# Low weights ahead of the second gather, first rows turned block by block, third list inside the second expert's products

## The edit

On GpSimd the low parts of all of the first slot's weights go ahead of the second gather, and the first slot's rows are no longer split there. The first slot's rows are turned block by block, each block behind its own gather's semaphore; ScalarE makes their high part and VectorE their low part from the same bank. The second list runs one step earlier, and its fifth judging stands ahead of the first low part. The third list's ties, ranks and numbers go between the second expert's products, and the fourth and fifth lists come back in two stages to the steady order.

```diff
@@ scalar
-                rows(0, c)
+                eng.wait_ge(g_t, c + 1)
+                eng.activation(xs_hi[:, c, 0:CAP], ps[:, (6, 4, 5)[c], 0:CAP], ACT.Copy).then_inc(g_full, 1)
@@ gpsimd
-                weights(s, LOOK)
-                weights(s, LOOK + 1)
+                ahead = FT if s == 0 else LOOK + 2
+                for f in range(LOOK, ahead):
+                    weights(s, f)
                 if s + 1 < E2:
                     gather(s + 1, [(p_tk, 2 * s + 1)])
-                for f in range(LOOK + 2, FT):
+                for f in range(ahead, FT):
                     weights(s, f)
...
             gather(0, [(x2_out, OUT2)])
-            weights(0, 1)
-            for c in range(KC):
-                rows(0, c)
-            for f in range(2, LOOK):
+            for f in range(1, LOOK):
                 weights(0, f)
@@ vector
+            def first_rows(c):
+
+                eng.wait_ge(g_full, c + 1)
+                eng.tensor_tensor(xs_lo[:, c, 0:CAP], ps[:, (6, 4, 5)[c], 0:CAP], xs_hi[:, c, 0:CAP].bitcast(fp32), ALU.subtract).then_inc(g_lo, 1)
...
                 low_part(s - 1, 5)
+                if s == 2:
+                    low_part(s - 1, 6)
                 judge(s + 1, 5)
                 close(s + 1)
-                low_part(s - 1, 6)
+                low_part(s - 1, 7 if s == 2 else 6)
...
             find(1, 4)
+            for c in range(KC):
+                first_rows(c)
+            judge(1, 4)
             low_part(0, 0)
-            judge(1, 4)
             find(1, 5)
...
-                low_part(s - 1, 7)
+                if s > 2:
+                    low_part(s - 1, 7)
@@ tensor
-            for t in range(3):
+            for t in range(4):
                 counts(1, t)
                 narrowed(1, t)
-            for c in range(KC):
-                gathered(0, c)
+            for b in range(QB):
+                eng.wait_ge(g_one[b], 16)
+                for c in range(KC):
+                    t = eng.transpose(ps[:, (6, 4, 5)[c], b * P:(b + 1) * P], xg[:, b, c * P:(c + 1) * P], ident)
+                    if b == QB - 1:
+                        t.then_inc(g_t, 1)
 
             products(0, 0, 2)
-            counts(1, 3)
+            counts(1, 4)
...
-            products(0, 18, 28)
+            products(0, 15, 25)
             numbers(1)
...
+            products(1, 0, 2)
             ties(2)
+            products(1, 2, 8)
             ranks(2)
-            with eng.Fori(2, E2 - 2) as s:
+            products(1, 8, 18)
+            numbers(2)
+            at_part = 18
+            for t in range(STEPS - 1):
+                in_count, in_flags = STEADY[t]
+                products(1, at_part, at_part + in_count)
+                counts(3, t)
+                products(1, at_part + in_count, at_part + in_count + in_flags)
+                narrowed(3, t)
+                at_part += in_count + in_flags
+            products(1, at_part, TURNED)
+            gathered(2, 0)
+            gathered(2, 1)
+            products(1, TURNED, TURNED + 1)
+            counts(3, STEPS - 1)
+            products(1, TURNED + 1, TURNED + 2)
+            narrowed(3, STEPS - 1)
+            products(1, TURNED + 2, TURNED + KC)
+            gathered(2, 2)
+            products(1, TURNED + KC, TURNED + KC + 2)
+            ties(3)
+            products(1, TURNED + KC + 2, 2 * FT * KC)
+
+            products(2, 0, 2)
+            ranks(3)
+            products(2, 2, 13)
+            numbers(3)
+            at_part = steps(3, 13)
+            products(2, at_part, TURNED)
+            gathered(3, 0)
+            gathered(3, 1)
+            ties(4)
+            products(2, TURNED, TURNED + KC)
+            gathered(3, 2)
+            products(2, TURNED + KC, TURNED + KC + 3)
+            ranks(4)
+            products(2, TURNED + KC + 3, 2 * FT * KC)
+
+            with eng.Fori(4, E2 - 2) as s:
                 around(s)
```

More of the change, by code:

```diff
@@ L267, in layered_mixture_kernel @@
         g_in = sem("g_in")
+        g_one = [sem(f"g_one{b}") for b in range(QB)]
         g_t = sem("g_t")
@@ L572, in gather @@
                     eng.indirect_dma_start(out=xg[:, b, :], out_offset=None, in_=x2_rows,
-                                           in_offset=bass.IndirectOffsetOnAxis(ap=idx[:, s, b:b + 1], axis=0)).then_inc(g_in, 16)
+                                           in_offset=bass.IndirectOffsetOnAxis(ap=idx[:, s, b:b + 1], axis=0)).then_inc(g_one[b] if s == 0 else g_in, 16)
             def rows(s, c):
@@ L1347, in gathered @@
                 if c == 0:
-                    eng.wait_ge(g_in, s * (16 * QB) + 16 * QB)
+                    eng.wait_ge(g_in, s * (16 * QB))
                 eng.wait_ge(m_lo, s * FT + (c + 1))
@@ L1360, in up_part @@
                     eng.wait_ge(g_full, s * KC + max(c + 1, 2))
-                    eng.wait_ge(g_lo, s * KC + (c + 1))
+                    eng.wait_ge(g_lo, s * KC + max(c + 1, 2))
                 m = three(ps[:, 4 + f % SLOTS, 0:CAP], w_hi[:, f, c * P:(c + 1) * P], w_lo[:, f, c * P:(c + 1) * P],
@@ L1421, in _ @@
             late_down(58, TD * FT)
-            for t in range(3):
+            for t in range(4):
                 counts(1, t)
                 narrowed(1, t)
-            for c in range(KC):
-                gathered(0, c)
+            for b in range(QB):
[4 more added lines that the diff above has]
+                        t.then_inc(g_t, 1)
             products(0, 0, 2)
-            counts(1, 3)
+            counts(1, 4)
             products(0, 2, 3)
-            narrowed(1, 3)
+            narrowed(1, 4)
             products(0, 3, 5)
-            counts(1, 4)
+            counts(1, 5)
             products(0, 5, 6)
[L1435 to L1438, removed]
             narrowed(1, 5)
-            products(0, 9, 13)
+            products(0, 6, 10)
             ties(1)
-            products(0, 13, 18)
+            products(0, 10, 15)
             ranks(1)
-            products(0, 18, 28)
+            products(0, 15, 25)
             numbers(1)
-            products(0, 28, 30)
+            products(0, 25, 28)
             counts(2, 0)
-            products(0, 30, 31)
+            products(0, 28, 29)
             narrowed(2, 0)
-            products(0, 31, 33)
+            products(0, 29, 33)
             counts(2, 1)
@@ L1477, in _, with steps @@
             STEADY = [(3, 1), (3, 1), (2, 1), (4, 1), (2, 1), (3, 1)]
[L1479 to L1483, removed]
+            def steps(s, at_part):
                 for t in range(STEPS):
@@ L1490, in around @@
                     at_part += in_count + in_flags
+                return at_part
+            def around(s):
+                products(s - 1, 0, 10)
+                numbers(s)
+                at_part = steps(s, 10)
                 products(s - 1, at_part, TURNED - 1)
```

## The computation

```python
def _moe2_ref(x, w_gate, w1, w2):
    cap = N // E                      # 384
    flat = (x @ w_gate).flatten()
    order = np.argsort(-flat)
    ...
    for idx in order:                 # greedy: best pairs first
        tok, e = int(idx) // E, int(idx) % E
        if assigned[tok] >= 0 or counts[e] >= cap:
            continue
        assigned[tok] = e
        counts[e] += 1
        ...
    for e in range(E):
        mask = assigned == e
        h = np.maximum(x[mask] @ w1[e], 0.0)
        out[mask] = h @ w2[e]
```

## The kernel as it stood

| | |
|---|---|
| time, median of 3 | 1247.98 us (1247.76 to 1251.57) |
| the profiled execution's own time | 1250.98 us |
| its span | 1249.2 us |
| TensorE matmul busy | 1184.3 us (95%) |
| VectorE busy | 603.3 us (48%) |
| GpSimd busy | 361.8 us (29%) |
| mean granted TensorE clock | 0.978 |
| share of the chain that ended last | PE 81%, DVE 9%, issue 5%, POOL 3% |

### One profiled run, no edit

The page is one execution under the profiler, slowest core; times in us unless marked ns, Lnnn a source line. Parts: engine busy times, 40 slices in busy tenths (PEclk is TensorE's granted clock), DMA queues, the critical chain, the costliest instruction groups (busy, mean ns, idle before and its releaser), DMA issues.

```text
span 1249.2 us, 22921 instructions
## 1 busy us (share of the span) xinstructions
PE 1184.3 (95%) x8662; PEld 1061.9 (85%) x8662; DVE 603.3 (48%) x1612; ACT 305.2 (24%) x669; POOL 361.8 (29%) x286
## 2 busy tenths in 40 slices
PE   4788999999999999999999999999998789999997
PEld 3666999999899999999999999998786678888997
DVE  8999221222322222224444287877563566665511
ACT  5676111111111111111111111112102123333552
POOL 5676300004300001700000520000005346666884
PEclk9999999999999999999999999999996789999999
DMA  7776100001100000300000100000031333343531
GB/s 268 251 269 241 52 0 0 0 0 50 51 0 0 0 0 0 114 0 13 13 12 0 31 20 25 25 25 26 1 128 45 121 110 102 124 132 97 170 102 38
DMA packets 29709, 82.93 MB, mean 66 GB/s; under 512 B 3936, under 2 KB 8416, under 8 KB 29664
## 3 DMA queue, kind: packets, MB, share of 16 engines
q1 hardware_dynamic: 26592, 72.89, 17.5%
q0 software_dynamic: 3072, 9.44, 2.3%
HBM read 72.88 MB, written 9.44 MB: 66 GB/s over the span
## 4 chain that ended last, share of the span: by engine, by line
PE 81%; DVE 9%; issue 5%; POOL 3%; ACT 1%; DMA 0%; DVEq 0%; ACTq 0%; POOLq 0%
PE ps L1183 26%; PE ps L1185 25%; PE ps L1184 25%; PE ps L1304 2%; POOL w_lo L566 1%; DVE ks L662 1%; DVE att L695 1%; DVE rs L667 1%; DVE own L685 1%; DVE st L677 1%; DVE xs L703 1%; POOL xg L572 1%; PE ps L1318 1%; PE ps L1251 1%; PE ps L1352 0%
## 5 line engine op out<-in xcount | busy, mean ns | idle before, releaser
L746 DVE SCALAR_TENSOR_TENSOR h_lo<-ps,h_hi 128x512 fp32r<-128x512 f32 x176 | 121.6, 692 | 403.5 <-ACT h_hi L429 403.0
L1183 PE MATMUL ps<-w_hi,h_hi 128*128 128x384 f32 x904 | 310.4, 343 | 1.6 <-DVE h_lo L746 1.5
L1185 PE MATMUL ps<-w_hi,h_lo 128*128 128x384 f32 x904 | 304.8, 337 | 0.0
L1183 PE MATMUL ps<-xs,w_hi 128*128 (+2 forms) x768 | 297.3, 387 | 7.9 <-POOL w_lo L566 6.4
L1184 PE MATMUL ps<-w_lo,h_hi 128*128 128x384 f32 x904 | 304.2, 337 | 0.0
L1185 PE MATMUL ps<-xs,w_lo 128*128 (+2 forms) x768 | 294.5, 383 | 0.0
L1184 PE MATMUL ps<-xs,w_hi 128*128 (+2 forms) x768 | 294.2, 383 | 0.0
L429 ACT ACTIVATE h_hi<-ps 128x512 fp32r<-128x512 f32 x176 | 105.5, 600 | 626.2 <-PE ps L1185 626.2
L566 POOL TENSOR_TENSOR w_lo<-w_raw,w_hi 128x768 fp32r<-128x768 f32 x64 | 116.1, 1836 | 260.6 <-ACT w_hi L449 260.3
L499 POOL TENSOR_TENSOR w_hi<-w_raw,zero_t 128x768 fp32r<-128x768 f32 x28 | 41.1, 1468 | 510.3 <-PE ps L1185 510.3
L1183 PEld LDWEIGHTS ps<-w_hi,h_hi 128*128 128x128 f32 x904 | 170.5, 189 | 8.7 <-issue 1.9
(11 more groups left out here) (176 smaller groups left out, 1071.2 us busy)
## 6 DMA issues: line engine op xcount, KB each, us to landing
w_raw<-experts SPq DMA_DIRECT2D x96, 384.0 KB, 3.1
rkv<-rkv_tok SPq DMA_DIRECT2D x24, 576.0 KB, 4.4
rk<-rk_t SPq DMA_DIRECT2D x24, 512.0 KB, 3.5
x_rows<-x_tok SPq DMA_DIRECT2D x4, 768.0 KB, 3.5
gate_two<-w_gate_rows SPq DMA_DIRECT2D x4, 384.0 KB, 3.2
w_raw<-w_gate_rows SPq DMA_DIRECT2D x8, 192.0 KB, 2.3
x_rows<-x_tok SPq DMA_DIRECT2D x8, 192.0 KB, 2.1
xg<-x_rows,idx POOLq DMA_INDIRECT x24, 3.2
```

What stands on the lines that cost most here:

```text
L746: eng.scalar_tensor_tensor(out=h_lo[:, f % SLOTS, :], in0=ps[:, 4 + f % SLOTS, :], scalar=0.0, in1=h_hi[:, f % SLOTS, :].bitcast(fp32), op ...
L1183: eng.matmul(out, a_hi, b_hi_, start=first, stop=False)
L1185: return eng.matmul(out, a_lo, b_hi_, start=False, stop=last)
```

## Forecast, written ahead of the run

The prediction took TensorE, busy or waiting on a neighbour with each pause also costing clock, to set the pace. Its terms, 10 + 1 - 5, made 6 us less, passing to the end: 1242 us, range 1233 to 1249.

## Measured

Run time stayed within half a per cent, up by 0.25%.

The changed kernel takes 1251.76 us, median of 20 runs (1249.22 to 1255.39), beside 1248.10 us for the kernel before, median of 20 runs taken with it. The ratio is 1.0025 with a 95% interval of 1.0014 to 1.0037: slower by a quarter of a per cent, small but clear of the noise (3.1 us by the ratio, 3.7 us by the two medians).

What follows compares the result with a forecast made beforehand.

Steps and rivals of the forecast that it cites:

- the low weights: First expert: splitting the last two low weight tiles ahead of the second gather removes TensorE's 6.4 us wait and some 4 us of half speed: about 10 us.
- the pause ahead of the second expert: Pause of about 4.5 us, now filled with products, returns as some 4 us at the ninth part; gain 0 to 3 us.
- new waits at the later lists: Third and fourth lists come later than in the steady order, so rows' transposes wait for VectorE's low parts: 4 to 5 us.
- change the first products by under 1 us net: First expert: turning rows by blocks, low part on VectorE, and one list step in the gather wait: under 1 us net.
- The other side: New waits of 2 to 4 us each drop the clock, some 3 us each; three eat the gain: 1251 us; slower 0.12.

## Looking back

### Why the prediction was wrong

The forecast was 1242 us, range 1233 to 1249: 10 us less for the low weights, some 1 us less for the pause ahead of the second expert, 5 us more for new waits at the later lists. The kernel took 1251.76 us, beside 1248.10 us before.

**The main cause.** The change is one gain and two losses. Splitting all of the first expert's low weights ahead of the second gather gives some 11 us: that part alone took 1239.14 us (ratio 0.9911). The other changes to the first stage take 7.2 us of it back (first stage changed, the rest as before: 1246.31 us), and the new order of the second and third experts' products takes 6.6 us more (5.6 us when it is the only change). Both losses are TensorE standing for VectorE, whose fixed queue has steps of the token lists and low parts of the hidden layer in an order that no longer fits the order in which TensorE asks: 3.40 us for the one-hots of the second list in the first stage, and 4.44 us for a low part in the second, with half clock behind both. Moving low parts in VectorE's queue, with nothing else touched, brings the changed kernel to 1243.16 us (three of them later in the first stage) or to 1242.33 us (three of them earlier in the second stage). The two moves were not run together.

**Right: the low weights are worth about 10 us.** The forecast took 6.4 us of wait and some 4 us of half clock; measured alone it was some 11 us. In the changed kernel too the wait for GpSimd is gone. The error was to carry this price over into a kernel in which the same stretch had been reordered.

**Wrong, and the step that failed: "change the first products by under 1 us net".** The forecast put the rest of the first stage's changes (rows turned block by block, one list step taken into the wait for the gather) at under 1 us; they cost 7.2 us. The second list's steps come three product parts sooner on TensorE, and the forecast counted only work that moves, not who could follow. VectorE could not: low parts stand in its queue ahead of the list's next step, and the first of those below wait for products that TensorE makes at half clock (0.50 and 0.61 in the windows from 950 to 970 us). The timeline of the changed kernel shows the queue (idle time before an instruction and its cause in brackets):

```profile
960.93 0.56 DVE L879 SCALAR_TENSOR_TENSOR h_lo<-ps,h_hi 128x384 fp32r<-128x384 f32 x1 [3.06 <-ACT h_hi L465]
961.40 0.14 DVE L948 TENSOR_SCALAR_CACHE_REDUCE okays<-ps 32x8 bf16<-32x8 f32 x1
961.62 0.18 PE L1323 MATMUL ps<-minus,units 128*128 128x1 bf16 x1 [1.25 <-DVE okays L948]
...
966.03 0.56 DVE L879 SCALAR_TENSOR_TENSOR h_lo<-ps,h_hi 128x384 fp32r<-128x384 f32 x1 [2.12 <-ACT h_hi L465]
...
970.42 0.56 DVE L879 SCALAR_TENSOR_TENSOR h_lo<-ps,h_hi 128x384 fp32r<-128x384 f32 x1 [0.71 <-ACT h_hi L465]
...
971.63 1.45 DVE L901 TENSOR_SCALAR upper_key<-bits 128x24 f32<-128x24 int16 x1
...
977.45 1.21 DVE L918 TENSOR_TENSOR onehot<-ps,cb 128x1024 bf16<-128x1024 f32 x1
...
974.98 0.34 PE L1195 MATMUL ps<-xs,w_lo 128*128 128x384 f32 x1
978.72 0.80 PE L1352 MATMUL ps<-rhs,onehot 128*128 128x6 bf16 x24 [3.40 <-DVE onehot L918]
979.38 0.67 PE L1193 MATMUL ps<-xs,w_hi 128*128 128x384 f32 x1
979.85 0.52 PE L1194 MATMUL ps<-xs,w_hi 128*128 128x384 f32 x1
```

VectorE idles 3.06, 2.12 and 0.71 us in front of low parts while the judging, the new keys and the list's removal stand behind them; TensorE waits 1.25 us for that judging. In the kernel before, where TensorE came to the same steps later, VectorE stood 0, 0.16 and 0 us in front of the same three:

```profile
962.39 0.55 DVE L879 SCALAR_TENSOR_TENSOR h_lo<-ps,h_hi 128x384 fp32r<-128x384 f32 x1
...
967.94 0.56 DVE L879 SCALAR_TENSOR_TENSOR h_lo<-ps,h_hi 128x384 fp32r<-128x384 f32 x1 [0.16 <-DVE eids L957]
...
971.54 0.53 DVE L879 SCALAR_TENSOR_TENSOR h_lo<-ps,h_hi 128x384 fp32r<-128x384 f32 x1
```

So TensorE asks for the one-hots sooner and gets them no sooner. Counted from the GpSimd instruction ahead of the first gather (941.33 us here, 942.57 us before), it asks at 34.0 us instead of 35.1, and VectorE ends them at 37.3 us instead of 35.9. With three low parts moved later in the queue they end at 32.4 us; full clock also came back 4 us sooner in that trace. Not all of the delay is the queue: 1.27 us of it is one small VectorE instruction of the list (971.63, `upper_key`) that took 1.45 us beside a GpSimd split instead of 0.18 us (last section). How much of the 7.2 us belongs to each was not measured apart.

The one-hots end at 978.66 us, TensorE has waited 3.40 us for them, and its next products take 0.67 and 0.52 us, where the last one ahead of the wait took 0.34: the clock is back at its lower level (1.2 of 2.4 GHz), and it stays there until about 988 us, nine us at half speed. So the change exchanged one pause with half clock behind it for another one. Which low part stands ahead of which step could have been counted beforehand, at TensorE's speed of that stretch; the forecast made such a count for the second expert's stage, and not for the first.

The gain and the two losses do not add up for each trace: the half clock behind a pause is a large part of each, and the first stage, with the same program, took 59.4, 61.2 and 63.6 us in three traces.

**Right in kind, too kind in size: the second expert's pause.** The forecast said that the pause in front of the second expert would come back among its products, at the first down product (its second matrix), which needs a low part that VectorE makes behind place and one-hots, at some 4 us, and that 0 to 3 us would be gained. The wait is there, with 4.44 us:

```profile
1014.45 0.69 PE L1193 MATMUL ps<-w_hi,h_hi 128*128 128x384 f32 x1 [4.44 <-DVE h_lo L879]
...
1046.28 0.90 PE L1362 MATMUL ps<-cf,xg 128*128 128x128 f32 x3 [1.67 <-DVE h_lo L879]
```

The gain is not: the wait took the clock down again (products of 0.52 to 0.69 us until 1019), as the old one had. The term of 4 to 5 us for new waits where the later experts' rows are turned was near: they come to 2.1 us in the second stage and 1.6 us in the third (longest 1.67 and 1.26 us), and the 1.67 us one also took the clock down, to 0.83 in its window. Together the two stages lost 5.5 us in the traces (2.9 and 2.6) and 5.6 to 6.6 us by the runs, where the forecast's terms left 1 to 5 us of loss and its sum took 4.

**The other side was named, with its price.** The forecast's strongest way to a slower kernel, 1251 us, was three new pauses of 2 to 4 us that each drop the clock. The trace has three that do, with 3.40, 4.44 and 1.67 us, and the kernel takes 1251.76 us. That the number fits so well is in part luck: one of the three stood in the first stage, where none was looked for, one is shorter than named, and the gain that they ate was 11 us and not 10. The range ended at 1249 us, below the price just named.

**The clock.** What all three stretches share is what TensorE did before the clock fell: it stood still, for 3.40, 4.44 and 1.67 us. The Trainium skill, page "TensorE: Matmul & The Clock Gate", section "What's actually happening", has it that "the default state is throttled, and activity releases the throttle"; the rows agree, with 0.59 in the busy window after the first of these pauses. Not every pause does it: one of 3.03 us left the clock at 1.00 (last section).

### What to carry to other kernels

Where engines run fixed queues, moving a step earlier on one engine is worth only what the next engine's queue lets through: for each move, list what stands ahead of the answer in that queue, and at what speed it will be ready. Price the parts of a compound change one by one: the largest part here was a gain of 11 us and was handed back by two reorderings that cost 6 to 7 us each. And where the clock falls behind a pause, a new pause half as long can cost most of what the removed one did: by estimate from the traces, 3.40 us and half of nine us at half clock here, against 6.4 us and some 4 us there.

### What the runs showed of the hardware

**A small VectorE instruction stood still for a GpSimd one.** The conversion of the upper keys (128x24, from int16) took 1.45 us in the changed kernel, where it began 0.44 us behind the start of a low-weight split on GpSimd, and 0.18 us where only the weights' order was changed. It ended at 973.08 us, the split at 973.04:

```profile
971.19 1.85 POOL L568 TENSOR_TENSOR w_lo<-w_raw,w_hi 128x768 fp32r<-128x768 f32 x1 [2.55 <-ACT w_hi L450]
```

```profile
970.68 0.18 DVE L897 TENSOR_SCALAR upper_key<-bits 128x24 f32<-128x24 int16 x1
```

In the two more traces with that first stage (only the first stage changed, and low parts moved in the second stage alone) it took 1.44 and 1.36 us and ended within 0.05 us of the split's end. The Trainium skill, page "SBUF — State Buffer", section "SBUF: two separate sides", calls the port pair of these two engines "an exclusive lock, not a bandwidth split", which the one that starts first keeps for the whole instruction, where the VectorE one uses both pairs of ports or has two inputs in SBUF; the three ends agree. Which ports this conversion used no run shows. The longer instruction alone is 1.27 us of the 3.40 us that TensorE waited. With three low parts moved later in the first stage it met no split and took 0.18 us.

**The clock's price of a pause is not fixed.** A pause of 3.40 us in the changed kernel was followed by some nine us at half clock. A pause of 3.03 us at the same place, in the kernel that had only its first stage changed, left the clock at 1.00 in the windows from 970 to 990 us (columns: window; busy time and instructions of TensorE, its weight loads, VectorE, ScalarE and GpSimd; granted clock; share and GB/s of DMA):

```profile
970.00:980.00 10.00, 6.69 (x40) 6.06 (x38) 9.18 (x27) 2.45 (x4) 2.13 (x2) 1.00 0.70 244
980.00:990.00 10.00, 10.00 (x134) 8.76 (x134) 5.06 (x13) 2.44 (x4) 5.21 (x6) 1.00 0.22 60
```

And with the lists' steps back at their old places a pause of 1.3 us was followed by half clock some 2 us later (0.77 and 0.55 in the same two windows). What decides between them was not tried here.
